# VectorE makes all low parts, two input transfers change places, and scores of chunk 5 go between two updates

### Which function is being tuned?

```python
# attention with decay: batch 2, heads 8, sequence 768, head width 64
for b in range(nb):
    intra = (q_b @ k_b.T * Dmask) @ v_b
    inter = (q_b * lam_pow) @ kv_state
    out[:, :, sl] = intra + inter
    kv_state = lam_block * kv_state + (k_b * rev_pow).T @ v_b
# x: the heads side by side, 2 x 768 x 512
xk = mu_k * x + (1 - mu_k) * x_prev
xr = mu_r * x + (1 - mu_r) * x_prev
k = relu(xk @ w_k)                  # 512 -> 1024
v = k * k @ w_v                     # 1024 -> 512
x = sigmoid(xr @ w_r) * v
gate = sigmoid(sum(conv_w[j] * x_shifted[j] for j in range(5)))
return (gate * (x @ w_val)) @ w_out
```

### What does the change do?

GpSimd makes no low part of a weight any more. VectorE makes all four pieces of w_k, both of w_r and all four of w_v, 128x1024 each: piece 0 of w_k between the states of chunks 9 and 10, the rest of w_k and w_r before the mixing of xr, w_v after it and before the loop over the hidden tiles. One low part of xk moves from after the state of chunk 9 to before the state of chunk 8. ScalarE makes the high parts of w_v before its loop instead of in it, and two of w_k before it takes chunks 8 and 9 out of PSUM. In the DMA queue q and k of chunk 4 change places with the k and v of chunk 3. q and k of chunk 5 keep their place in the queue, the tenth of the input transfers. On TensorE, update(2) goes ahead of scores(5).

```diff
--- before.py
+++ after.py
@@ -147,7 +147,6 @@
             sem(z) for z in "p_ready state_ready kdec_ready qd_ready faded_ready x_ready".split()]
         wk_hi, wk_lo, wr_hi, wr_lo, wv_hi, wv_lo, w2_hi, w2_lo = [
             sem(z) for z in "wk_hi wk_lo wr_hi wr_lo wv_hi wv_lo w2_hi w2_lo".split()]
-        wk_lo_mid = sem("wk_lo_mid")
         (xk_part, xk_full, xk_hi, xk_lo, xr_part, xr_full, xr_hi, xr_lo) = [
             sem(z) for z in "xk_part xk_full xk_hi xk_lo xr_part xr_full xr_hi xr_lo".split()]
         h_done, r_done, v_done, val_done, proj_done = [
@@ -234,8 +233,12 @@
             load_kv(1)
             load_qk(3)
             load_kv(2)
+            load_qk(4)
             load_kv(3)
-            for p in range(2, NP - 1):
+            load_qk(5)
+            load_kv(4)
+            load_kv(5)
+            for p in range(3, NP - 1):
                 load_qk(2 * p)
                 load_qk(2 * p + 1)
                 load_kv(2 * p)
@@ -294,11 +297,6 @@
                     nc.gpsimd.tensor_tensor(
                         qd[:, n % 4, :], qk[i][:, 0, :],
                         qdec[:, :, :].rearrange("p a i -> p (a i)"), ALU.mult).then_inc(qd_ready, 1)
-
-            def low(w, raw, i, hi, lo):
-                pool.wait_ge(hi, i + 1)
-                cols = slice(i * PIECE, (i + 1) * PIECE)
-                nc.gpsimd.tensor_tensor(w[1][:, cols], raw[:, cols], f32(w[0][:, cols]), ALU.subtract).then_inc(lo, 1)
 
             nc.gpsimd.memset(ident[:, :], 0.0).then_inc(ident_z, 1)
             pool.wait_ge(ident_z, 1)
@@ -318,12 +316,6 @@
                 decay_k(2 * p + 1)
                 decay_q(2 * p)
                 decay_q(2 * p + 1)
-            for i in (0, 3):
-                low(wk, wk_raw, i, wk_hi, wk_lo)
-            for i in range(2):
-                low(wr, wr_raw, i, wr_hi, wr_lo)
-            for i in range(4):
-                low(wv, wv_raw, i, wv_hi, wv_lo)
 
         @block.scalar
         def _(act):
@@ -442,16 +434,18 @@
             high(wk, wk_raw, 0, wk_here, wk_hi)
             fade(9)
             mix_high(0, 3, 0)
+            high(wk, wk_raw, 1, wk_here, wk_hi)
             fade(10)
+            for i in range(2, 4):
+                high(wk, wk_raw, i, wk_here, wk_hi)
             evacuate_x(4)
-            for i in range(1, 3):
-                high(wk, wk_raw, i, wk_here, wk_hi)
-            evacuate_x(5)
-            high(wk, wk_raw, 3, wk_here, wk_hi)
             for i in range(2):
                 high(wr, wr_raw, i, wr_here, wr_hi)
+            evacuate_x(5)
             for k in range(KT):
                 mix_part(0, k, 1)
+            for i in range(4):
+                high(wv, wv_raw, i, wv_here, wv_hi)
 
             for t in range(NT):
                 for n in range(FT):
@@ -460,8 +454,6 @@
                     relu(t, n)
                     if n > 0:
                         kk_high(t, n - 1)
-                    if t == 0 and n >= KT:
-                        high(wv, wv_raw, n - KT, wv_here, wv_hi)
                 if t == 2:
                     for k in range(KT):
                         sigmoid_gate(0, k)
@@ -635,14 +627,18 @@
                     mix(0, 3, 0)
                     mix_low(0, 0, 0)
                     mix_low(0, 1, 0)
+                    mix_low(0, 2, 0)
                 if p == 4:
-                    mix_low(0, 2, 0)
                     mix_low(0, 3, 0)
-                if p == 5:
-                    low(wk, wk_raw, 1, wk_hi, wk_lo_mid)
-                    low(wk, wk_raw, 2, wk_hi, wk_lo_mid)
+                    low(wk, wk_raw, 0, wk_hi, wk_lo)
+            for i in range(1, 4):
+                low(wk, wk_raw, i, wk_hi, wk_lo)
+            for i in range(2):
+                low(wr, wr_raw, i, wr_hi, wr_lo)
             for k in range(KT):
                 mix(0, k, 1)
+            for i in range(4):
+                low(wv, wv_raw, i, wv_hi, wv_lo)
 
             for t in range(NT):
                 for n in range(FT):
@@ -701,11 +697,9 @@
 
         @block.tensor
         def _(pe):
-            def three_pass(to, pairs, ahead=None):
+            def three_pass(to, pairs):
                 last = len(pairs) - 1
                 for i, (left, right) in enumerate(pairs):
-                    if ahead:
-                        ahead(i)
                     nc.tensor.matmul(to, left(0), right(0), start=(i == 0), stop=False)
                     nc.tensor.matmul(to, left(0), right(1), start=False, stop=False)
                     done = nc.tensor.matmul(to, left(1), right(0), start=False, stop=(i == last))
@@ -793,10 +787,8 @@
                     pe.wait_ge(xk_lo, KT * (t + 1))
                     if t == 0:
                         pe.wait_ge(p_ready, 2 * NCH)
-                if t == 0 and n in (0, 6):
-                    pe.wait_ge(wk_lo, n // 6 + 1)
-                if t == 0 and n in (2, 4):
-                    pe.wait_ge(wk_lo_mid, n // 2)
+                if t == 0 and n % 2 == 0:
+                    pe.wait_ge(wk_lo, n // 2 + 1)
                 if t == 0 and n == 2:
                     pe.wait_ge(x_ready, NP - 1)
                 if t == 0 and n == 4:
@@ -823,15 +815,11 @@
             def value(t, m):
                 if m == 0:
                     pe.wait_ge(kk_lo, FT * (t + 1))
-
-                def piece_of_wv(f):
-                    if t == 0 and m == 0 and f % 2 == 0:
-                        pe.wait_ge(wv_lo, f // 2 + 1)
-
+                    pe.wait_ge(wv_lo, 4)
                 pe.wait_ge(sq_ready, FT * t + KT + m + 1)
                 three_pass(ps[:, bank_of("mlp", t, FT + KT + m), :],
                            [(lambda z, f=f: wv[z][:, f * DM + m * P:f * DM + (m + 1) * P], lambda z, f=f: kk[z][:, f, :])
-                            for f in range(FT)], piece_of_wv).then_inc(v_done, 1)
+                            for f in range(FT)]).then_inc(v_done, 1)
 
             def val(t, m):
                 if m == 0:
@@ -885,8 +873,8 @@
             inter(2)
             attend(2)
             scores(4)
+            update(2)
             scores(5)
-            update(2)
             update(3)
             inter(3)
             attend(3)
```

### Where does the old version spend its time?

How to read it: one execution, slowest core, us unless ns; L and a number is a source line. 1 busy time by engine, 2 the same in 40 slices (tenths; PEclk the granted TensorE clock), 3 DMA queues, 4 the chain that set the end, 5 groups by cost and what they waited for, 6 DMA issues and landing times.

```text
span 278.4 us, 4259 instructions
## 1 busy us (share of the span) xinstructions
PE 270.4 (97%) x1740; PEld 226.5 (81%) x1740; DVE 169.8 (61%) x249; ACT 125.5 (45%) x223; POOL 46.1 (17%) x34
## 2 busy tenths in 40 slices
PE   8989988999989999999999999999999999999996
PEld 8879867888868888888888888888888888888886
DVE  6756994499979304355786635337977599415000
ACT  2327772869668213456821134659216305412121
POOL 1866790824920000000000000000000000000000
PEclk9999999999999999999999999999999999999999
DMA  6999995000000000000000000250000000310323
GB/s 248 415 392 415 405 408 221 1 0 2 0 0 0 0 2 0 0 0 2 0 0 0 5 0 0 93 211 0 0 0 2 0 0 0 115 38 0 113 78 113
DMA packets 7506, 22.83 MB, mean 82 GB/s; under 512 B 960, under 2 KB 1216, under 8 KB 7488
## 3 DMA queue, kind: packets, MB, share of 16 engines
q1 hardware_dynamic: 7488, 22.57, 21.0%
HBM read 19.42 MB, written 3.15 MB: 81 GB/s over the span
## 4 chain that ended last, share of the span: by engine, by line
PE 75%; DVE 14%; DMA 4%; issue 3%; SPq 2%; ACT 1%; ACTq 0%; DVEq 0%
PE ps L709 24%; PE ps L711 24%; PE ps L710 24%; DMA qk<-in_qk 4%; DVE kk_l L560 3%; DVE xr_f L540 3%; DVE pT L516 2%; DVE xk_f L540 2%; DVE kk_f L555 2%; PE ps L725 1%; PE ps L780 1%; SPq L219 1%; DVE xr_l L546 1%; DVE xk_l L546 1%; ACT wr_h L352 1%
## 5 line engine op out<-in xcount | busy, mean ns | idle before, releaser
L709 PE MATMUL ps<-kk_h,wv_h 128*128 128x512 f32 x96 | 37.5, 390 | 1.1 <-DVE kk_l L560 1.1
L709 PE MATMUL ps<-xk_h,wk_h 128*128 128x512 f32 x96 | 37.6, 392 | 0.0
L710 PE MATMUL ps<-kk_l,wv_h 128*128 128x512 f32 x96 | 37.4, 389 | 0.0
L711 PE MATMUL ps<-xk_h,wk_l 128*128 128x512 f32 x96 | 37.4, 389 | 0.0
L710 PE MATMUL ps<-xk_l,wk_h 128*128 128x512 f32 x96 | 37.4, 389 | 0.0
L711 PE MATMUL ps<-kk_h,wv_l 128*128 128x512 f32 x96 | 37.3, 389 | 0.0
L579 DVE SCALAR_TENSOR_TENSOR gate<-x,prm,gate 128x512 f32<-128x512 f32 x48 | 32.6, 745 | 0.0
L555 DVE SCALAR_TENSOR_TENSOR kk_f<-ps,ring 128x512 f32<-128x512 f32 x24 | 16.5, 687 | 23.8 <-ACT ring L375 23.8
L375 ACT ACTIVATE ring<-ps 128x512 f32<-128x512 f32 x24 | 14.3, 596 | 26.0 <-PE ps L711 26.0
L392 ACT ACTIVATE gate<-x,prm 128x512 f32<-128x512 f32 x12 | 8.6, 724 | 38.3 <-DVE x L565 38.3
L560 DVE TENSOR_TENSOR kk_l<-kk_f,kk_h 128x512 fp32r<-128x512 f32 x24 | 21.2, 882 | 1.8 <-ACT kk_h L379 1.8
(11 more groups left out here) (72 smaller groups left out, 500.5 us busy)
## 6 DMA issues: line engine op xcount, KB each, us to landing
qk<-in_qk SPq DMA_DIRECT2D x12, 512.0 KB, 11.4
kv<-in_kv SPq DMA_DIRECT2D x10, 512.0 KB, 12.4
out<-out_sb SPq DMA_DIRECT2D x11, 256.0 KB, 2.0
wk_raw<-in_w_k SPq DMA_DIRECT2D x4, 512.0 KB, 13.9
wv_raw<-in_w_v SPq DMA_DIRECT2D x4, 512.0 KB, 11.6
wr_raw<-in_w_r SPq DMA_DIRECT2D x2, 512.0 KB, 15.0
w_raw<-in_w_val SPq DMA_DIRECT2D x2, 512.0 KB, 4.4
w_raw<-in_w_out SPq DMA_DIRECT2D x2, 512.0 KB, 6.9
```

What stands on the lines that cost most here:

```text
L709: nc.tensor.matmul(to, left(0), right(0), start=(i == 0), stop=False)
L710: nc.tensor.matmul(to, left(0), right(1), start=False, stop=False)
L711: done = nc.tensor.matmul(to, left(1), right(0), start=False, stop=(i == last))
```

### What were the times without the change?

| What | us |
|---|---|
| median of 3 runs (lowest, highest) | 280.3 (280.12, 280.46) |
| the profiled execution's own time | 280.23 |
| its span | 278.4 |
| TensorE matmuls busy (share of the span) | 270.4 (97%) |
| VectorE busy | 169.8 (61%) |
| ScalarE busy | 125.5 (45%) |
| GpSimd busy | 46.1 (17%) |
| update of chunk 10 on TensorE, start and length | 39.60, 0.69 |
| GpSimd's four low parts of w_v, start and length | 66.63, 11.44 |
| first matmul of `hidden(0, 0)`, start | 43.07 |
| first matmul of `value(0, 0)`, start | 79.27 |

### What was expected?

The prediction took TensorE, busy 97% of the span, to bound the kernel, so only its few early waits could be won. Terms 1.5 + 1.1 + 0.5 = 3.1 us took 280.3 to 277.2 us, range 276.4 to 278.6.

### Did it help?

Faster: a run takes 0.91% less time than it did.

The changed kernel takes 277.83 us (median of 6 runs, 277.65 to 278.47) against 280.38 us before (6 runs, 280.12 to 281.18): ratio 0.9909, 95% interval 0.9894 to 0.9925, so 2.55 us less. The profiled executions have spans of 278.4 and 276.0 us.

The account below looks back on a forecast made before the run.

Parts of the forecast that it names:

- The first value tile: TensorE's wait of 1.1 us there, for VectorE's last low parts of kk, was to go: 1.1 us.
- 9.4 us more work: VectorE's 8 more pieces, against 8.0 us idle before mixing xr and some 11 us back from slowed work, 52 to 79 us.
- The state of chunk 10: End of attention: TensorE's wait of 1.6 us for this state, to which VectorE came late, was to shrink by 1.5 us.
- VectorE is free at about 40.0: Before the state of chunk 10: after one low part (0.65 us) and piece 0 of w_k (1.2 us), near update 10's end.
- The start: q and k for scores(4) one transfer sooner, update(2) filling time until chunk 5: inter(3) 0.6 us earlier, counted as 0.5.
- an earlier start on TensorE is kept to the end: TensorE hardly waits from the first value tile on; whatever it wins before that, it keeps to the end.
- The other side: ScalarE and VectorE finish w_v after about 64 us, not 55; receptance waits, kernel about 281.5 us; slower: 0.04.
- the limit of 64 us: If w_v on ScalarE and VectorE ends after about this time, receptance waits for its inputs and its bank.

Follow-up runs that it names:

- run 43: Not a label but a count: the unchanged kernel before was run 43 times beside the experiments.

### Why was the prediction right in sum and wrong in parts?

**The main cause.** GpSimd's subtractions, which make low parts (a number less its rounded high part) of the weights, held up VectorE's, and VectorE was what TensorE waited for, once at the end of attention and once at the first value tile. With all low parts on VectorE both costs shrink, together 2.25 us of the 2.4 us by which the profiled span fell (2.55 us in the medians). That it is GpSimd's work and not the waits on its results was shown by dead work: one subtraction of 128x1024 on GpSimd, for which nothing waits, made VectorE's piece beside it take 2.91 us for 1.21, brought the state of chunk 10 1.74 us later and the kernel from 277.8 to 281.1 us. Some 1.5 us of that are the held piece, since the two runs at full granted clock took 279.2 and 279.5 us; the rest is a lower clock. Seven dead subtractions later made mixing xr take 7.13 us for 2.74 and the kernel 287.4 us.

The Trainium skill, page "SBUF — State Buffer", section "SBUF: two separate sides", says that VectorE and GpSimd share a pair of ports as an exclusive lock: a VectorE operation with two inputs in SBUF and a GpSimd operation that reads SBUF don't share them, one waits until the other has ended. The traces agree: the held piece ended 1.09 us after GpSimd's subtraction had ended, where it takes 1.21 us alone, and the square of the relu, which has one input in PSUM, took 0.68 us beside GpSimd as without it.

**The sum.** The prediction added 1.5 us for the state of chunk 10, 1.1 us for the first value tile and 0.5 us for an earlier start, 3.1 us in all; 2.55 us came. In the profiled executions the terms were 1.0, 1.3 and nothing that lasts. The forecast of 277.2 us lay 0.6 us below the 277.83 us measured: two terms were too large by 0.5 us each and one too small by 0.2 us, so the sum owes its fit to the size of the first two terms and not to the third.

**The first value tile: right.** The prediction gave 1.1 us for the end of the wait for the low parts of kk. With nine of the ten pieces moved and attention left as it was, the wait was gone and TensorE went from the first hidden tile to the first value tile in 34.91 us for 36.20; the kernel took 278.98 us. In the changed kernel VectorE ended kk at 69.5 us (said: near 70) and TensorE asked at 77.0 (said: about 76). That VectorE could take 9.4 us more work rested on its idle time before mixing xr (8.0 us, now 1.7) and on the time that its slowed operations lost: four mixings of xr, three low parts of kk and one mixing of xk had taken 11 us too much.

Before the change the lateness was in VectorE's own queue: it had no idle time from 52.6 to 79.2 us, and GpSimd's last piece of w_v was ready at 78.1 us, before the last low part of kk. One thing is not separated. ScalarE's new order let VectorE begin to mix xr 2.65 us sooner in the kernel with nine pieces moved (49.91 for 52.56), more than the 1.1 us of the wait; the slowed operations had cost 11 us. Whether ScalarE's order alone would have ended the wait was not tested.

**The state of chunk 10: right in kind, too large.** The prediction gave 1.5 us. The last inter of attention and the first hidden tile began 0.98 us sooner, and between the kernel with nine pieces moved and the changed kernel lie 1.2 us of span (277.2 and 276.0). With the old order of the transfers on both sides it is 0.9 us (277.2 and 276.3). The step that failed is "VectorE is free at about 40.0": it counted one low part of xk as gone from behind the state of chunk 9, but started from the old end of that state, though the same low part, about 0.6 us, now stands before the state of chunk 8. VectorE's queue has no gap from there on. The state of chunk 9 came at 38.58 and not at 37.79: 0.59 us for this low part, and 0.20 us that VectorE already was late, as GpSimd's decayed q of chunk 7 ended 0.19 us later in this execution. Then the remaining low part of xk took 0.97 us, not 0.65, as GpSimd's decayed q of chunks 10 and 11 ran until 39.33. GpSimd itself had been held: its copy of k of chunk 10, started at 35.31 beside the added low part, took 1.54 us for 1.06. VectorE was free at 40.94. That its queue decides was shown by one more piece of w_k in front of the state: the state came 1.02 us later and the span grew by 1.0 us.

**The row of the wait misleads.** TensorE's wait for this state fell only from 1.6 to 1.4 us, and to 0.7 us in the changed kernel with the old order of the transfers, which is not faster. A wait says how early the waiter came as much as how late the other was; the gain is read from the time at which the state is there.

**The start: wrong.** The prediction gave 0.5 us for q and k of chunk 4 one transfer sooner with the update filling the gap. With that part alone the profiled span was 278.4 us, as before, and the median 280.7 us (ratio 1.0016, 0.9993 to 1.0038; 280.4 us for both kernels if only runs at full granted clock are taken); without it the changed kernel's ratio was 0.9906, with it 0.9909. TensorE's inter(3) did start sooner, at 19.53 us for 19.92, and so did VectorE's sum of the state after it, at 23.38 us for 23.77. But its three operations that mix xk then ran against GpSimd's decayed q of chunk 7, which waits for a transfer and so did not move: they took 3.00 us for 2.57. In all eight profiled executions they end 1.86 to 1.88 us after that copy, whether they begin at 26.05 or at 26.88 us. The step that failed is that an earlier start on TensorE is kept to the end; it stopped at VectorE. That GpSimd's copy holds them is read from these rows, and is of one kind with the dead work; the copy itself was not taken away.

**The other side: not seen.** The fear that w_v on ScalarE and VectorE would end after 64 us did not come true: VectorE ended w_v and began its loop at 56.1 us. The last low part of xr that the receptance tile needs ended at 62.8 us, and TensorE asked at 66.1, so there were 3.4 us of room. That makes the limit of 64 us too late; from these rows I estimate about 59.5. With dead work on GpSimd VectorE began its loop at 60.1 us and TensorE waited 6.8 us at the receptance tile, but about 6.0 us of that came from four low parts slowed inside the loop and not from the late begin.

### What carries over to other kernels?

Before an elementwise operation is given to GpSimd to relieve VectorE, look at what VectorE does beside it: if both read two operands from SBUF, the time is not hidden, and a mean of 882 ns in a group whose members take 0.68 us otherwise is the sign. When an engine's queue has no idle time up to a wait that counts, count all that was put into or taken out of that queue since its last gap, not only what stands next to the wait. And before counting an earlier start, follow it to the engine that is waited for last and ask which of the things beside it hang on a transfer that has not moved.

### What did the runs show of the hardware?

With one dead piece on GpSimd TensorE waited 2.7 us for the state of chunk 10, and its granted clock fell: 0.70, 0.50 and 0.94 in the stretches of 2 us from 43 to 49 us, 0.50 being 1.2 GHz, and the work from the first hidden tile to the first receptance tile took 25.60 us for 24.05. In the profiled executions with waits of 0.7 to 2.1 us at the same place it stayed at 1.00 there.

The mean granted clock of each run shows that the fall comes in some runs of a kernel and not in others, and that it came more often in the kernels with the longer wait. Every run counted below has either 0.998 or more or 0.992 to 0.994 (the kernel before was run 43 times beside the experiments):

| Wait for the state of chunk 10, profiled (us) | Kernel | Runs at 0.992 to 0.994 |
|---|---|---|
| 0.7 | changed, old order of the transfers | 0 of 6 |
| 1.4 | changed | 0 of 6 |
| 1.6 | before | 5 of 43 |
| 1.6 | nine pieces moved | 1 of 7 |
| 1.9 | changed, one more piece | 5 of 10 |
| 2.1 | before, new order of the transfers | 5 of 12 |
| 2.7 | changed, one dead piece on GpSimd | 8 of 10 |

In the kernels with four or more such runs, their median lies 1.4 to 1.8 us above that of the other runs of the same kernel in the same comparison. So the wait of 2.7 us cost more than its length, and a median over few runs depends on how many of them the clock hit. Only one of the runs with a lower mean clock was profiled, so that the clock falls at this wait in the others too is not shown, and the wait of a run that was not profiled is not known; if it does, the shorter waits can cost more than their length too.
